# Convolution stage: order of copies and exponentials on ScalarE, and of gates, row numbers and low parts on VectorE

### What is the reference?

```python
# x: (4, 3584, 192); 8 heads of 24 columns, 7 taps each
w = softmax(weight)                        # (8, 7)
rows = causal_convolution(x, w)            # out[b,s,h] = sum_k w[h,k] * x_pad[b, s+k, h]
x = rows.reshape(14336, 192)

# first mixture: 8 experts 192 -> 1024 -> 192, top 1, skipped where x @ w_skip <= 0
e = argmax(x @ w_gate); g = softmax(x @ w_gate)[e]
x[do] = x[do] + g * (relu(x[do] @ w1[e]) @ w2[e])

# second mixture, for all rows, with a bias on the logits by modality
logits = x @ w_gate2 + modality_bias[modality_id]
e = argmax(logits); g = softmax(logits)[e]
out = g * (relu(x @ w1b[e]) @ w2b[e])
```

### What was edited?

In a step, ScalarE makes the first half's transposed copy and the exponentials ahead of its first row read. VectorE makes the gates and the row numbers between the low parts of the first and of the second half; the first half's logits are read after the second low part. Steps 0 and 1 and the code behind the last step keep their order.

```diff
@@ scalar, step(i, b, k)
                     past = not static or i >= 1
-                    read_conv(i, b, k, 0)
                     if past:
                         hi_xt(i - 1, b, (k - 1) % GB, 0)
                     if not static or i >= 3:
                         exps(i - 2, b, (k - 2) % GB)
+                    read_conv(i, b, k, 0)
                     if past:
                         hi_xt(i - 1, b, (k - 1) % GB, 1)
                     read_conv(i, b, k, 1)
@@ vector, step(i, b, k)
                     if past:
                         lo_xt(i - 1, b, (k - 1) % GB, 0)
-                        lo_xt(i - 1, b, (k - 1) % GB, 1)
                     if not static or i >= 3:
                         gate_weight(i - 2, b, (k - 2) % GB)
-                    if past:
-                        read_logits(i - 1, b, (k - 1) % GB, 0)
-                    if not static or i >= 3:
                         dest(i - 2, b, (k - 2) % GB)
                     if past:
+                        lo_xt(i - 1, b, (k - 1) % GB, 1)
+                        read_logits(i - 1, b, (k - 1) % GB, 0)
                         read_logits(i - 1, b, (k - 1) % GB, 1)
                         route(i - 1, b, (k - 1) % GB)
                         fold_lo(dve, p_fold, *folding(i, b, k))
```

### Where does the old version spend its time?

One profiled execution on the slowest core, in us unless ns is written; L12 is line 12 of the kernel. 1 busy time (PEld: TensorE's weight loads), 2 busy tenths in 40 slices (PEclk: granted clock), 3 DMA queues, 4 the chain that ended last, 5 costly groups with the idle time before them and its releaser, 6 DMA issues.

```text
span 1205.3 us, 26951 instructions
## 1 busy us (share of the span) xinstructions
PE 1122.6 (93%) x8405; PEld 1086.4 (90%) x8406; DVE 663.1 (55%) x1951; ACT 456.7 (38%) x864; POOL 467.0 (39%) x584
## 2 busy tenths in 40 slices
PE   6888989858999999999997999999999999999996
PEld 5776777648999999999997999999999999999996
DVE  4555555646777778877774444444444444444444
ACT  2433333314544535553533333333333333333333
POOL 5465555544434334424433333333333333333334
PEclk9879777768999999999997999999999999999998
DMA  6644444134524244234223311111111111111110
GB/s 160 178 132 127 129 128 125 50 122 125 163 62 117 57 123 111 76 99 118 54 92 97 101 41 43 40 40 40 40 40 40 40 40 40 40 41 44 43 40 21
DMA packets 85360, 97.16 MB, mean 81 GB/s; under 512 B 26706, under 2 KB 76198, under 8 KB 85330
## 3 DMA queue, kind: packets, MB, share of 16 engines
q1 hardware_dynamic: 69290, 67.91, 21.6%
q0 software_dynamic: 15072, 28.47, 7.4%
q10 hardware_dynamic: 968, 0.43, 0.1%
HBM read 64.59 MB, written 33.96 MB: 82 GB/s over the span
## 4 chain that ended last, share of the span: by engine, by line
PE 82%; DVE 6%; issue 5%; another core or an unknown queue 3%; ACT 2%; SPq 1%; DMA 1%; POOL 0%; ACTq 0%; DVEq 0%; POOLq 0%
PE banks L1137 35%; PE banks L1150 22%; PE banks L1146 10%; PE banks L533 2%; DVE valid L1325 1%; PE banks L1129 1%; PE banks L531 1%; PE banks L1127 1%; PE banks L1126 1%; PE banks L230 1%; PE banks L546 1%; PE banks L545 1%; PE banks L231 1%; PE banks L241 1%
## 5 line engine op out<-in xcount | busy, mean ns | idle before, releaser
L1137 PE MATMUL banks<-xt,w_up 128*128 128x256 f32 x3600 | 452.9, 284 | 11.6 <-issue 11.2
L1137 PEld LDWEIGHTS banks<-xt,w_up 128*128 128x128 f32 x3600 | 448.5, 190 | 13.8 <-issue 13.7
L1150 PE MATMUL banks<-w_dn,hid_hi 128*128 128x384 f32 (+1 forms) x1440 | 441.9, 369 | 2.4 <-DVE hid_lo L1383 2.4
L1260 ACT ACTIVATE hid_hi<-banks 128x512 fp32r<-128x512 f32 x360 | 213.8, 598 | 511.1 <-PE banks L1137 455.5
L1146 PE MATMUL banks<-w_dn,hid_lo 128*128 128x192 f32 (+1 forms) x1440 | 359.5, 257 | 0.0
L1383 DVE SCALAR_TENSOR_TENSOR hid_lo<-banks,hid_hi 128x512 fp32r<-128x512 f32 x360 | 244.9, 690 | 186.1 <-ACT hid_hi L1260 152.8
L1146 PEld LDWEIGHTS banks<-w_dn,hid_lo 128*128 128x128 f32 x1440 | 277.6, 193 | 0.0
L1150 PEld LDWEIGHTS banks<-w_dn,hid_hi 128*128 128x128 f32 x1440 | 274.3, 190 | 2.8 <-DVE hid_lo L1383 1.5
L351 POOL DMA_INDIRECT out<-y_both,idx x114 | 112.2, 984 | 241.9 <-DVE y_both L1377 211.4
L1057 POOL TENSOR_TENSOR split<-ahead,split 128x256 fp32r<-128x256 f32 x91 | 62.2, 683 | 279.9 <-ACT split L1249 279.9
L505 POOL DMA_INDIRECT buckets<-rows,idx x128 | 120.7, 943 | 104.9 <-DVE idx L827 68.3
(11 more groups left out here) (208 smaller groups left out, 1168.3 us busy)
## 6 DMA issues: line engine op xcount, KB each, us to landing
ahead<-buckets SPq DMA_DIRECT2D x92, 202.0 KB
x_in<-in_x SPq DMA_DIRECT2D x16, 672.0 KB
stage<-in_w SPq DMA_DIRECT2D x11, 768.0 KB
kept<-buckets SPq DMA_DIRECT2D x33, 202.0 KB
stage<-in_w SPq DMA_DIRECT2D x11, 512.0 KB
stage<-in_w SPq DMA_DIRECT2D x22, 256.0 KB
w_turned<-in_w_t SPq DMA_DIRECT2D x8, 512.0 KB
buckets<-empty SPq DMA_DIRECT2D x18, 202.0 KB
```

The costliest lines, as they stand in the source:

```text
L1137: mm = nc.tensor.matmul(o, w_up[:, slot, w, f * P:(f + 1) * P], xt[:, a * UNIT:(a + 1) * UNIT], start=(m == 0), stop=(m == len(terms) - 1))
L1150: mm = nc.tensor.matmul(p_y[:, t, 0:2 * COLS], hid_hi[:, f, c], w_dn[:, slot, f, :, 0:COLS], start=(f == 0), stop=(f == FT - 1))
L1260: nc.scalar.activation(hid_hi[:, 2 * b:2 * b + 2, :], p_h[:, b % HB, :].rearrange("p (f c) -> p f c", f=2), ACT.Relu).then_inc(hi_done, 1)
```

### How fast was the old version?

| | |
|---|---|
| time, median of 3 runs | 1211.19 us (1211.07 to 1211.55) |
| the profiled execution | 1206.99 us, span 1205.3 us |
| busy PE / DVE / ACT / POOL | 1122.6 / 663.1 / 456.7 / 467.0 us |
| 160 to 200 us: PE / DVE / ACT / POOL busy | 36.32 / 21.45 / 12.05 / 21.07 us of 40.00 |
| mean granted clock, 160 to 200 us | 0.74 |
| mean granted clock, 280 us and later windows | 1.00 |

### What was expected?

The prediction took TensorE to set the pace of the convolution stage. Its terms were 0 in thirteen steps and a gain of about 0.95 us at the end, giving 1210.2 us, range 1203 to 1224.

### Faster or slower?

New time over old: 1.0313, so slower.

| | before | after |
|---|---|---|
| time, median (range) | 1211.09 us (1207.48 to 1211.91) | 1247.73 us (1244.57 to 1251.47) |
| ratio to before, 95% interval | | 1.0313 (1.0295 to 1.033) |
| span of the profiled execution | 1205.3 us | 1252.7 us |

The change costs 3.1%. The prediction was 1210.2 us, with 1224 as its upper end.

A forecast was written before the change was run, and what follows sets the result against it.

The forecast's parts named there:

- TensorE sets the pace: Convolution stage: TensorE's matmuls follow one another, apart from one 1.0 us hole, and VectorE and ScalarE wait for it.
- scatters start some 5 us earlier: GpSimd in the convolution stage: scatters start some 5 us earlier, with slack inside the stage, so no cost.
- If their signal arrives with the recorded end, near 190.6: VectorE's row numbers need TensorE's ranks; if signalled near 190.6, the low part ends at about 194, under 1 us later.
- The way to the other side: Rival: rank signal held back, VectorE stands at row numbers, thirteen steps cost about 29 us: 1240 us; slower given 0.31.
- ScalarE: gain and cost 0: ScalarE in a step: first row read moves behind copy and exponentials, still done before the next convolution; change 0.
- The gates fill the hole: VectorE in a step: the gates fill the hole ahead of the second low part; sum 0 in thirteen steps.
- About 0.95 us at the end: Behind the last step: routing ends 1.06 us earlier, removing TensorE's 0.95 us wait for a pick; gain about 0.95 us.

### Why was the prediction wrong?

**The main cause.** In the convolution stage most of TensorE's signals are held back while GpSimd issues a stream of eight scatters. Without a pause in the stream they came 1 to 2 us after its end in most steps; with GpSimd kept busy otherwise between the fourth and the fifth scatter, they came in that pause. So a step is the stream of scatters (9.7 us) and the way from its end to the next row numbers, which start the next stream. In the kernel before, the held signals were the ranks and what follows them. When they came, VectorE had only one logits read (0.4 us) ahead of the row numbers, and the gap on GpSimd was 4.4 us. In the kernel after, the row numbers no longer wait for logits, the stream starts ahead of the signals that close a step, and it holds the next step's first convolution piece and transposes. When these are released at 208.6, ScalarE's copy, VectorE's low part and the gates all lie ahead of the row numbers at 212.19, and the gap is 7.3 us. Three steps were longer still (gaps of 8.1 to 9.7 us): there the second logits were held to the end of the stream too. GpSimd's idle time ahead of these scatters grew by 46.3 us, the profiled span by 47.4 us. With the row numbers alone put back behind the first logits, the kernel took 1212.8 us.

**"TensorE sets the pace."** This step failed, and it is the root of the miss. TensorE was read as full because its records follow one another, and so the scatters' stream was given slack. With one more scatter of 1.25 us in each group, which writes nothing, the kernel took 1231.5 instead of about 1210 us, and GpSimd's 4.4 us gap did not shrink. The 4.4 us that looked like slack were the return path of a loop. The prediction let the scatters start some 5 us earlier and took this for harmless; the earlier start is the larger part of the loss.

**"If their signal arrives with the recorded end, near 190.6."** The forecast of no cost on VectorE hung on this condition for the ranks, and it did not hold. The semaphore record of the kernel before has the rank signal at 196.69, 6.1 us late. (In the kernel after, the ranks are issued later, and in most steps their signal is on time; see the next paragraph.) The 2.55 us of "remote" ahead of a logits copy whose matmuls were recorded long before was the visible sign, and the prediction used it only for the rival. The Trainium skill, Perfetto Trace Analysis, section Tensor Engine Instruction, says that the end shown for a matmul is estimated and that the semaphore update is pushed after it, on PSUM's acknowledgement. The traces agree that record and signal are two things: 190.57 against 196.69 for these ranks.

**The way to the other side.** The prediction's rival, in which the rank signal is held back too, got the sign and the held signals, with 1240 us for a measured 1247.7, but its mechanism is not what happened, so that the number came close is luck. It had VectorE stand at the row numbers and TensorE's second logits start late. In the kernel after, the ranks are issued late (192.3 in one step), and in most steps their signal comes at once. That mechanism alone was made by holding the stream back until the first logits were read, with all other orders of the change kept: 1227.6 us, and 1.0 us more than before in most steps. The other 20 us come with the early start of the stream.

**"ScalarE: gain and cost 0."** Right for ScalarE's part alone, on the old VectorE order: 1211.8 us, ratio 0.9994. VectorE's part without ScalarE's was not run, so what the late row read adds to the long loop (TensorE waited 13.2 us for row reads there between 100 and 250 us, and not at all with ScalarE's part alone) stays open.

**"The gates fill the hole."** Nearly harmless: with ScalarE's new order and the gates between the low parts, and only the row numbers put back, the kernel took 1212.8 us, ratio 1.0032 (0.9999 to 1.0064), though three of ten executions took 1222 to 1225 us. So the move of the row numbers is the loss, all but a few us.

**Where the step is long or short.** Row numbers ahead of the logits, with both low parts in front of them, gave 1229.4 us, mainly a mixture of steps of 13.5 and of 17 to 19 us. So the wait for the first logits, which looked like a needless 0.5 us, keeps the loop short: it holds the start of the stream behind TensorE's signals. What exactly tips a step from one form to the other was not isolated.

**"About 0.95 us at the end."** This gain, from routing ending earlier behind the last step, was not measured by itself and is of no weight: the end of the stage came some 47 us later in the profiled execution.

### What carries over to other kernels?

Where a consumer waits ("remote" in the views) for work that the trace shows as long done, treat the signal and not the record as the time of the work, and ask which transfers run until it comes. Idle time of an engine between two bursts is slack only if a burst can be made longer for nothing; one extra dummy item in the burst tells. Before work is moved ahead, ask what it starts: here the row numbers start 9.7 us of scatters, and their place decides which signals these hold up.

### What did the runs show of the hardware that was not expected?

- While GpSimd issued eight scatters, TensorE's semaphore signals were raised up to 6 or 7 us behind the recorded ends, most in a burst that began 0.9 to 1.7 us after the last scatter's recorded end; with the stream split, the burst came in the pause. Signals due in the first 2 us of a stream were on time, those due later mostly not; in the stream at 227.72 of the kernel before, one due 6.6 us in still was. The burst does not wait for the scatters' data: in the stream of the kernel after that ended at 154.32 it came at 155.31 to 156.10, and packets of these scatters moved until 157.49. ScalarE's signals to VectorE were not late (0.95 us from the start of a 0.92 us copy to the low part that waits for it). One stream of the kernel before had no direct loads beside it, and its ranks were signalled 5.1 us late too. Which part of the chip holds the signals is open, and so is whether the matmuls themselves are late with them. The Trainium skill, Perfetto Trace Analysis, section DMA Instruction — SWDGE (GPSIMD), says that the profiled end of such an instruction is the end of descriptor generation, not of the movement of data; the traces agree: the last scatter of a stream in the kernel before ended at 195.02 by its record, and its packets moved from 195.59 to 196.17.
- In some steps of the kernel before, held signals came out singly, 1.44 to 1.51 us apart (136.44, 137.88, 139.32, 140.83). In the kernel after, SyncE's two issues of an input load within a stream were 1.42 us apart, against 0.52 us outside of a stream in the kernel before:

```profile
199.91 0.02 SPq L413 DMA_DIRECT2D x_in<-in_x  x1
201.33 0.01 SPq L422 DMA_DIRECT2D x_in<-in_x  x1
```

```profile
183.16 0.33 SPq L413 DMA_DIRECT2D x_in<-in_x  x1
183.68 0.30 SPq L422 DMA_DIRECT2D x_in<-in_x  x1
```

- A scatter whose row numbers are all out of bounds takes GpSimd as long as a real one (0.94 us, 0.30 us behind the one before it).
